# Attention's k read in runs of four tokens and its heads paired by ScalarE, in a fused attention and MoE kernel

## The diff under test

k is read as q is: each partition takes four successive tokens of one head, in 1 KB pieces, into one of two new buffers `k_runs`. ScalarE copies both heads from there side by side into `k_in`, one step ahead, as the first thing of its step. TensorE's transposes of k write every fourth column, as those of q do, so the turned k is the same as before. The load of step i waits for the pairing of step i - 2 (it waited for the transposes of step i - 3), and TensorE waits for the pairing and not for the load.

```diff
+        k_runs = [carve(FULL).rearrange("p (h r) -> p h r", h=2) for _ in range(2)]
...
-        k_loaded = [sem(f"k_loaded{x}") for x in range(3)]
+        k_loaded = [sem(f"k_loaded{x}") for x in range(2)]
+        k_paired = sem("k_paired")
...
             def load_k(i):
-                j, b = STEP[i]
-                wait(sp, turned, i - 2)
+                (j, b), par = STEP[i], i % 2
+                wait(sp, k_paired, i - 1)
                 for h in range(2):
-                    sp.dma_start(k_in[i % 3][:, :, h * HD:(h + 1) * HD],
-                                 k[b, 2 * j + h, 0:FULL, :].rearrange("(c p) d -> p c d", p=128)
-                                 ).then_inc(k_loaded[i % 3], 16)
+                    sp.dma_start(k_runs[par][:, h, :],
+                                 k[b, 2 * j + h, 0:FULL, :].rearrange("(p c) d -> p (c d)", c=RUN)
+                                 ).then_inc(k_loaded[par], 16)
...
+            def pair_heads(i):
+                act.wait_ge(k_loaded[i % 2], 32 * (i // 2 + 1))
+                wait(act, turned, i - 2)
+                nc.scalar.activation(k_in[i % 3].rearrange("p c (h d) -> p h c d", h=2),
+                                     k_runs[i % 2].rearrange("p h (c d) -> p h c d", c=RUN),
+                                     ACT.Copy).then_inc(k_paired, 1)
...
             for h in range(2):
-                act.dma_start(k_in[0][:, :, h * HD:(h + 1) * HD],
-                              k[0, h, 0:FULL, :].rearrange("(c p) d -> p c d", p=128)).then_inc(k_loaded[0], 16)
+                act.dma_start(k_runs[0][:, h, :],
+                              k[0, h, 0:FULL, :].rearrange("(p c) d -> p (c d)", c=RUN)).then_inc(k_loaded[0], 16)
...
+            pair_heads(0)
             for s in range(STEPS + 2):
+                if s + 1 < STEPS:
+                    pair_heads(s + 1)
                 if s >= 5:
                     store_x(s - 5)
...
-                    pe.wait_ge(k_loaded[s % 3], 32 * (s // 3 + 1))
+                    pe.wait_ge(k_paired, s + 1)
...
-                    for c in range(RUN):
-                        nc.tensor.transpose(T_ps[:, 0, :].rearrange("p (t c) -> p c t", c=RUN)[:, c, :],
-                                            q_in[s % 3][:, c, :], ident)
-                    for c in range(RUN):
-                        nc.tensor.transpose(T_ps[:, 1, c * 128:(c + 1) * 128], k_in[s % 3][:, c, :], ident)
+                    for x, pairs in ((0, q_in[s % 3]), (1, k_in[s % 3])):
+                        for c in range(RUN):
+                            nc.tensor.transpose(T_ps[:, x, :].rearrange("p (t c) -> p c t", c=RUN)[:, c, :],
+                                                pairs[:, c, :], ident)
```

## The computation

```python
q = k = v = (4, 8, 576, 64)          # batch, heads, tokens, head dim; x: 2304 x 512

# attention inside chunks of 64 tokens
q_c, k_c, v_c = (t.reshape(B, H, 9, 64, D) for t in (q, k, v))
scores = scale * np.matmul(q_c, k_c.transpose(0, 1, 2, 4, 3))
scores = scores - np.max(scores, axis=-1, keepdims=True)
attn = np.exp(scores)
attn = attn / (np.sum(attn, axis=-1, keepdims=True) + 1e-09)
x = np.matmul(attn, v_c)             # back to tokens x (heads * D)

# first layer, d_ff 2048
h = x @ w_in
x = (h - np.tanh(h)) @ w_out

# router: softmax-like weights P (2304 x 8), 8 rounds of row and column scaling
# experts, F 1024
for e in range(8):
    out += P[:, e:e + 1] * (np.maximum(x @ w1[e], 0.0) @ w2[e])
```

## Where the time went without the edit

| what | value |
|---|---|
| median of 3 runs | 1999.14 us (1998.01 to 1999.16) |
| profiled execution: its time, its span | 2001.92 us, 2000.2 us |
| busy over the span | PE 98%, VectorE 62%, ScalarE 43%, GpSimd 31% |
| DMA packets of the first 80 us | 30742, of which 22891 under 512 B; 15.65 MB, mean 196 GB/s |
| one DMA of k (128 KB): median from issue to landing | 5.0 us |
| ScalarE's copies of the split of x (128x384), first 150 us | 14, mean 523 ns |
| granted TensorE clock, first 144 us | 1.00 in every stretch of 8 us |

### Its profile

One profiled execution on the slowest core, in us unless ns is written; L12 is line 12 of the kernel. 1 busy time (PEld: TensorE's weight loads), 2 busy tenths in 40 slices (PEclk: granted clock), 3 DMA queues, 4 the chain that ended last, 5 costly groups with the idle time before them and its releaser, 6 DMA issues.

```text
span 2000.2 us, 31797 instructions
## 1 busy us (share of the span) xinstructions
PE 1957.3 (98%) x11251; PEld 1800.4 (90%) x11251; DVE 1240.0 (62%) x1893; ACT 855.2 (43%) x1545; POOL 627.7 (31%) x829
## 2 busy tenths in 40 slices
PE   7899999999889999999999999999999999999999
PEld 6799999999789889998889988999888998899988
DVE  6887787887775456554565545655545655555553
ACT  5755555555443334433344333444334433344431
POOL 6612212112233333333333333333333333333330
PEclk9999999999999999999999999999999999999999
DMA  9622222233422122221522212222152221222211
GB/s 202 139 64 64 64 64 64 64 127 127 158 74 68 59 63 73 73 73 52 199 80 74 74 52 65 73 72 73 60 191 79 75 73 52 73 70 72 71 61 42
DMA packets 118203, 167.79 MB, mean 84 GB/s; under 512 B 33392, under 2 KB 66672, under 8 KB 118128
## 3 DMA queue, kind: packets, MB, share of 16 engines
q1 hardware_dynamic: 98288, 113.42, 19.3%
q0 software_dynamic: 18240, 52.97, 8.1%
q10 hardware_dynamic: 1600, 0.39, 0.1%
HBM read 151.01 MB, written 15.73 MB: 83 GB/s over the span
## 4 chain that ended last, share of the span: by engine, by line
PE 79%; DVE 7%; ACT 4%; DMA 3%; issue 3%; POOL 2%; SPq 1%; ACTq 0%; DVEq 0%; POOLq 0%
PE ps L1565 12%; PE ps L1567 12%; PE ps L1566 12%; PE ps L1692 12%; PE ps L1693 12%; PE ps L1691 12%; DMA up_raw<-in_moe_w 2%; PE ps L1638 2%; PE ps L1639 2%; PE ps L1640 2%; DVE up_lo L1078 1%; DVE up_lo L1083 1%; ACT up_hi L729 1%; POOL up_raw L613 1%; DMA up_raw<-in_moe_w_in 1%
## 5 line engine op out<-in xcount | busy, mean ns | idle before, releaser
L1565 PE MATMUL ps<-set_b,up_hi 128*128 128x384 f32 x1456 | 489.9, 336 | 13.0 <-DVE kept L1105 7.5
L1567 PE MATMUL ps<-set_b,up_lo 128*128 128x384 f32 x1456 | 487.8, 335 | 0.0
L1566 PE MATMUL ps<-set_b,up_hi 128*128 128x384 f32 x1456 | 487.7, 335 | 0.0
L588 POOL DMA_DIRECT2D up_raw<-in_moe_w x276 | 199.8, 728 | 454.3 <-DVE up_lo L1083 422.5
L1565 PEld LDWEIGHTS ps<-set_b,up_hi 128*128 128x128 f32 x1456 | 273.9, 188 | 18.9 <-DVE kept L1105 8.7
L1566 PEld LDWEIGHTS ps<-set_b,up_hi 128*128 128x128 f32 x1456 | 273.8, 188 | 3.0
L1567 PEld LDWEIGHTS ps<-set_b,up_lo 128*128 128x128 f32 x1456 | 273.8, 188 | 0.0
L1298 DVE SCALAR_TENSOR_TENSOR acc<-ps,P,acc 128x512 f32<-128x512 f32 x126 | 94.6, 751 | 281.8 <-PE ps L1693 281.8
L725 ACT ACTIVATE up_hi<-up_raw 128x768 fp32r<-128x768 f32 x120 | 101.2, 843 | 370.8 <-DMA up_raw<-in_moe_w 318.3
L1691 PE MATMUL ps<-dn,h 128*128 128x512 f32 x576 | 224.6, 390 | 1.5 <-DVE dn L1088 1.5
L1693 PE MATMUL ps<-dn_hi,h_lo 128*128 128x512 f32 x576 | 225.1, 391 | 0.0
(11 more groups left out here) (134 smaller groups left out, 3416.0 us busy)
## 6 DMA issues: line engine op xcount, KB each, us to landing
dn_raw<-in_moe_w SPq DMA_DIRECT2D x192, 256.0 KB, 2.7
up_raw<-in_moe_w POOLq DMA_DIRECT2D x92, 256.0 KB, 3.1
up_raw<-in_moe_w POOLq DMA_DIRECT2D x184, 128.0 KB, 2.8
dn_raw<-in_moe_w_out SPq DMA_DIRECT2D x48, 256.0 KB, 2.7
xs<-ring SPq DMA_DIRECT2D x28, 384.0 KB, 3.0
set_b<-xs SPq DMA_DIRECT2D x12, 768.0 KB, 5.6
up_raw<-in_moe_w_in SPq DMA_DIRECT2D x24, 256.0 KB, 2.7
up_raw<-in_moe_w_in SPq DMA_DIRECT2D x48, 128.0 KB, 2.8
```

The costliest lines, as they stand in the source:

```text
L588: pool.dma_start(up_raw[:, at * 256:at * 256 + width].rearrange("p (k f) -> p k f", f=128), w1_v[ds(e, 1), :, kt, f * 128:(f + 1) * 128].r ...
L1565: nc.tensor.matmul(dst, ah, bh, start=first and kt == 0, stop=False, skip_group_check=True)
L1566: nc.tensor.matmul(dst, ah, bl, start=False, stop=False, skip_group_check=True)
L1567: last = nc.tensor.matmul(dst, al, bh, start=False, stop=kt == 1, skip_group_check=True)
```

## A guess before measuring

The prediction took full DMA engines to bound the attention stage before, ScalarE after. Gains of 0.5 us (steps 5 to 15) and 2 us (first five), less 0.5 or so (first step), made 2 us: 1997.4 us, between 1992.8 and 2001.5.

## Timing with the edit

Run time stayed within half a per cent, up by 0.22%.

The kernel after takes 2001.11 us (median of 12 runs, 1999.33 to 2008.5), the kernel before 1997.42 us beside it (12 runs). The ratio is 1.0022, with a 95% interval of 1.0013 to 1.0032: slower, by 4.4 us by the ratio; the two medians lie 3.7 us apart. The profiled execution of after took 2008.5 us with a span of 2006.8 us. It is the longest of its 12, so its span overstates the difference; what follows goes by the attention stage in it.

What follows compares the result with a forecast made beforehand.

Steps and rivals of the forecast that it cites:

- Only the attention stage changes, and there the DMA engines are full: Attention stage: the only one to change; DMA engines full at a share of 1.13 and 207 GB/s.
- The packets go, and with them most of the waits on k: Attention stage: k from 1024 packets a step to 256, roughly a third of the stage's; most k waits go, some q.
- ScalarE becomes the limit: Attention steps 5 to 15: ScalarE needs about 3.9 us a step plus extras, about 44.5 us against about 45.
- The first five steps gain 2 us: First five attention steps: no store, ScalarE needs only 3.1 us, so the lost wait gains about 2 us.
- the 0.4 us a step: First five attention steps: gain forecast for each from the lost wait on k, about 2 us in all.
- The first step pays 0.5 us for its copy: First attention step: pays ScalarE's 0.6 us copy, partly made good by k's shorter transfer; 0.5 or so net.
- The strongest way to slower: Attention steps: late next-step k holds up in-order ScalarE's copy; 0.3 us in 15 steps, 2003.6 us; slower by over 0.2%: 0.14.

## Review

### Why the prediction was wrong: the wait moved to an engine that works in order

The cause. The change made the kernel slower by 0.22% (0.13 to 0.32%), about 4.4 us, and the main cause is the place where k is waited for. Before, TensorE waited for k when it came to turn it. After, ScalarE waits for k of the next step before it does anything for this one, one step earlier, and its store, exponential and copies stand behind that wait. The kernel before with this one wait added, and neither the copy nor the new reads, was 0.30% slower (ratio 1.0030, 1.0019 to 1.0042), and ScalarE's copies of steps 5, 7, 8 and 9 started within 0.3 us of those of the kernel after. With the loads of k issued a step earlier, into a third buffer and ahead of those of q and the tails, and all else of the change kept, the ratio to the kernel before was 0.9996 (0.9987 to 1.0004).

The forecast was 1997.4 us, a gain of 2. The median after, 2001.11 us, lies inside the stated range of 1992.8 to 2001.5, but by luck: the kernel before was also faster beside it (1997.42 us) than in the three runs that the forecast started from (1999.14). From that start a ratio of 1.0022 gives 2003.5 us, and the direction was wrong.

Point by point:

- Only the attention stage changes, and there the DMA engines are full. The place was right: the copy of step 18 started 4.2 us later, and the median of the whole kernel moved by about as much. The fullness was true at 48 to 56 us before the change (share 1.13), and after it from 16 to 32 us (1.12 and 1.18), where k of step 5 took 7.4 us from issue to use. But at 40 to 48 us the share was 0.67 while ScalarE waited 3.71 us for k of step 9: that load was late because it was issued late, not because the engines were full.
- The packets go, and with them most of the waits on k. This step failed. The packets went, four tenths of them where a third was forecast (30742 to 18324 in the first 80 us), and the reads changed alone made the kernel 0.16% faster (0.06 to 0.26%), 3.2 us. But TensorE had few waits on k to lose. Of its 8.6 us, 6.83 were the first load and 1.76 stood at step 10. And the change made new ones: ScalarE waited 17.8 us for k, 12.6 of them from the pairing of step 5 on. The same transfer was now wanted one step earlier, and the queue of loads had not been moved with it: k of step 9 stood behind a tail load released by the transposes of step 7, was issued at 42.38 us, and was wanted at 41.68.
- ScalarE becomes the limit, and steps 5 to 15 take 44.5 us, half a microsecond less than before. The sum added up ScalarE's work and had no term for its waits. The work was sized right: 0.63 us a copy, and with k a step ahead those ten steps took 43.1 us (27.54 to 70.59). With the waits they took 46.6 us (31.41 to 78.03), where they had taken 45.1. A copy of that size in every step, with no wait in it, cost nothing (0.9996, 0.9987 to 1.0004).
- The first five steps gain 2 us by the waits on k that they lose. They lost 2.6: from the copy of step 0 to that of step 5 it took 22.4 us, where it had taken 19.8. This is the larger part of the miss. TensorE's trace shows no wait for k in steps 1 to 9, so the 0.4 us a step stood for waits that were not there. At step 3 the kernel was 2.0 us ahead all the same, as forecast, but by luck: TensorE's work of steps 2 and 3 took about half the time (the eight transposes of q and k of step 2 took 1.09 us, where they had taken 1.97), and no wait on k was lost. Waits of 0.84 and 2.91 us for k of steps 4 and 5 then undid it. The load of k of step 5 was issued at 16.74 us, right behind 512 KB of first-layer weights.
- The first step pays 0.5 us for its copy. It paid nothing: the copy of step 0 started at 9.01 us, where it had started at 9.02.
- The strongest way to slower: ScalarE stands in order, so a late k of step s + 1 holds up the copy of step s. That is what happened. It was priced at 0.3 us in each of 15 steps, 4.5 us in all, against about 4.4 measured; that the sums agree is luck too, since the loss came in two jumps and not evenly. What failed was its chance, 0.14. The rows that the prediction went by do not show when k of a step is issued and when ScalarE would want it, though both stand in the timeline of before (issued at 38.83; the copy of step 7 ended at 39.20, so k would have had 0.4 us to land, where a DMA of k took 5.0 us at the median).

A rule of the Trainium skill bears on this. The page "DMA: Bandwidth & Descriptors", section "Rules for kernel authors", says to issue a DMA early, compute, and wait on its semaphore late; the runs here agree, with 1.0030 for waiting earlier and 1.0022 turned into 0.9996 by issuing earlier. The page "PSUM — Partial Sum Buffer", section "Engine vs sequencer instructions", calls the queues of ScalarE, VectorE and GpSimd "strict FIFO"; the timeline agrees, since the store of x, a weight copy, the exponential and the copy of step 8, which needed no k of step 9, started only after the 3.71 us wait.

The parts add up only roughly: -0.16% for the reads, -0.04% for the copy and +0.30% for the wait give +0.10%, where the change measured +0.22%; each part is uncertain by about 0.1%. With 256-byte pieces the wait may also cost another amount than with k's new reads. This was not separated.

### What to carry to other kernels

In this kernel, moving work onto an engine that had idle time was free only where what the work waits for had arrived; when a consumer moves a step earlier, move its load a step earlier too, buffers and place in the issuing queue included. Before such a change, read two times from the timeline: when the load is issued, behind what, and when the in-order engine would reach it. Add an engine's waits to its step, not its busy times alone.

### What the runs showed that was not expected

TensorE's early steps. With k read in 1 KB pieces TensorE worked twice as fast from step 2 on; with 256-byte pieces it did so only in the course of step 3 or after it. The eight transposes of q and k of step 2, in the kernel before the change (two groups of four, 1.97 us from the start of the first to the end of the second) and in the kernel after:

```profile
15.00 1.12 PE L1520 MATMUL ps<-attn 128*128 128x128 f32 x4 [1.28 <-ACT attn L672]
15.91 1.06 PE L1523 MATMUL ps<-attn 128*128 128x128 f32 x4
```

```profile
14.98 1.09 PE L1534 MATMUL ps<-attn 128*128 128x128 f32 x8 [1.28 <-ACT attn L674]
```

In steps 0 and 1 the eight took 1.94 and 1.97 us after the change as well. All three kernels with the longer reads have the fast step 2 and the three without have it not, one trace each. The granted clock is listed as 1.00 in all of these stretches, and the trace does not show the reason. About 2 us of what the longer reads gained by step 3 come with it.

The clock later on. TensorE's granted clock fell in the kernel after, to 0.79 between 24 and 32 us, to 0.58 between 48 and 56 and to 0.81 between 96 and 104, where it was 1.00 before the change. 0.58 is a mixture of the two levels, 1.2 and 2.4 GHz, mostly the lower. Before the drop at 48 us TensorE had been idle for longer than before the change: busy 5.72 of 8 us between 40 and 48, against 7.85. But in the kernel with k a step ahead it was busy only 5.22 of 8 us between 72 and 80, and the clock stayed at 1.00. The last attention product of the kernel after and of the kernel before, from their timelines:

```profile
95.68 2.19 PE L1566 MATMUL ps<-attn,v_at 128*64 128x64 f32 x36 [1.06 <-ACT acc L693]
```

```profile
91.51 1.27 PE L1554 MATMUL ps<-attn,v_at 128*64 128x64 f32 x36 [1.06 <-ACT acc L683]
```

The same 36 matmuls took 0.9 us longer at the lower clock, on the way to the end, and so did eight transposes at 49.53 us (1.97 us, where they took 1.09 at 41.74). From 96 to 104 us TensorE was busy for all 8 us at 0.81 of its clock; that is an estimated 1.5 us of its work, and it comes on top of the 4.2 us by which the copy of step 18 is late in this trace. The kernel with the wait alone had the same stretches, 0.60 at 48 to 56 us and 0.83 at 96 to 104, and lost 1.4 us in the last by the same estimate. So a stall cost more than its own length here. How much of the loss at steps 8 and 9 is the clock and how much the wait was not separated. The clock does not explain the loss without the wait: with the copy alone it fell too, to 0.79 between 32 and 40 us, and that kernel was no slower.
